# A fused attention and two-layer expert kernel: the last store's wait on VectorE, one k copy two ticks earlier, the first sums of squares behind a score

## The edit

Three things are changed. In the front, VectorE copies the k piece of tick 26 already in tick 24, behind the piece of that tick, and TensorE computes the sums of squares of the first block in tick 17, between score and transposition, where it had done so at the end of tick 16. At the end, GpSimd's code for the last scatter stands once behind the conditional steps (the slot's number comes from a new table `final`, the waits for earlier transfers from constants and a second chain of conditions), where it had stood in every branch; VectorE waits for the last scatter's completion in GpSimd's stead. GpSimd's program is given last in the block.

```diff
-        def run(eng, step, last):
-
+        def while_live(eng, n_used, do, t):
+
+            if t < STEPS:
+                with eng.If(n_used > t - 1):
+                    do(t)
+                    while_live(eng, n_used, do, t + 1)
+
+        def sure_steps(eng, step):
...
-            n_used = eng.value_load(used[0:1, 0:1], min_val=NTT, max_val=SLOTS)
-            to_the_end(eng, n_used, step, last, SURE)
+            return eng.value_load(used[0:1, 0:1], min_val=NTT, max_val=SLOTS)
+
+        def run(eng, step, last):
+
+
+            to_the_end(eng, sure_steps(eng, step), step, last, SURE)
...
@@ TensorE, front
+                if s == SS[0] + 1:
+                    sum_squares(0)
                 for j in TURN_AT.get(s, []):
                     turn_probs(j)
...
                 for c in SS_AT.get(s, []):
-                    sum_squares(c)
+                    if c:
+                        sum_squares(c)
...
@@ VectorE, front
-                if s == QK_BY_ACT - 1:
-                    for key in QK_AT.get(s, []):
-                        dst, src = evac_qk(dve, *key)
-                        dve.tensor_copy(dst, src).then_inc(s_qe, 1)
...
                 if EARLY <= s < QK_BY_ACT - 1:
-                    for key in QK_AT.get(s, []):
+                    for key in QK_AT.get(s, []) + (QK_AT.get(QK_BY_ACT - 1, []) if s == QK_BY_ACT - 3 else []):
                         dst, src = evac_qk(dve, *key)
                         dve.tensor_copy(dst, src).then_inc(s_qe, 1)
...
@@ GpSimd, end
-            def last(s):
-
-                pool.tensor_copy(idx_last[:, :], idx_scatter[:, bass.ds(s, 1)]).then_inc(s_ilast, 1)
-                pool.wait_ge(s_ilast, 1)
-                for n in range(4):
-                    pool.wait_ge(s_xg[n], 16 * len(range(n, min(s + 2 + AHEAD, SLOTS), 4)))
-                for n in range(2):
-                    pool.wait_ge(s_out[n], 16 * len(range(n, s, 2)))
-                pool.wait_ge(s_yo, s + 1)
-                pool.nop(nofuse=True)
-                pool.indirect_dma_start(out=out[:, :],
...
-            run(pool, step, last)
-            pool.wait_ge(s_last, 16)
+            def arrived(t):
+                if live(t, -AHEAD):
+                    pool.wait_ge(s_xg[(t + AHEAD) % 4], 16 * ((t + AHEAD) // 4 + 1))
+                pool.wait_ge(s_out[t % 2], 16 * ((t - 2) // 2 + 1))
+
+
+            n_used = sure_steps(pool, step)
+            s = pool.value_load(final[0:1, 0:1], min_val=NTT - 1, max_val=SLOTS - 1)
+            while_live(pool, n_used, lambda t: step(t, t % 4), SURE)
+            pool.tensor_copy(idx_last[:, :], idx_scatter[:, bass.ds(s, 1)]).then_inc(s_ilast, 1)
+            pool.wait_ge(s_ilast, 1)
+            for n in range(4):
+                pool.wait_ge(s_xg[n], 16 * len(range(n, SURE + AHEAD, 4)))
+            for n in range(2):
+                pool.wait_ge(s_out[n], 16 * len(range(n, SURE - 2, 2)))
+            while_live(pool, n_used, arrived, SURE)
+            pool.wait_ge(s_yo, s + 1)
+            pool.nop(nofuse=True)
+            pool.indirect_dma_start(out=out[:, :],
...
@@ VectorE, routing and end
+            link(dve, dve.tensor_scalar(final[:, :], incl[:, E - 1:E], float(EARLY_SLOTS - 1), None, ALU.add))
...
             run(dve, step, last)
+            dve.wait_ge(s_last, 16)
```

More of the change, by code:

```diff
@@ L301, in fused_kernel @@
         used = rx.put("used", [P, 1], i32)
+        final = rx.put("final_slot", [P, 1], i32)
         star_i = rx.put("early_expert", [P, 2], i32)
@@ L1743, in experts_pool @@
                 step(t, t % 4)
-            def last(s):
-                pool.tensor_copy(idx_last[:, :], idx_scatter[:, bass.ds(s, 1)]).then_inc(s_ilast, 1)
-                pool.wait_ge(s_ilast, 1)
-                for n in range(4):
-                    pool.wait_ge(s_xg[n], 16 * len(range(n, min(s + 2 + AHEAD, SLOTS), 4)))
-                for n in range(2):
-                    pool.wait_ge(s_out[n], 16 * len(range(n, s, 2)))
-                pool.wait_ge(s_yo, s + 1)
-                pool.nop(nofuse=True)
-                pool.indirect_dma_start(out=out[:, :],
-                                        out_offset=bass.IndirectOffsetOnAxis(ap=idx_last[:, 0:1], axis=0),
-                                        in_=yo_last[:, :], in_offset=None,
-                                        bounds_check=last_row[0], oob_is_err=False).then_inc(s_last, 16)
-            run(pool, step, last)
-            pool.wait_ge(s_last, 16)
+            def arrived(t):
[15 more added lines that the diff above has]
+            pool.indirect_dma_start(out=out[:, :],
+                                    out_offset=bass.IndirectOffsetOnAxis(ap=idx_last[:, 0:1], axis=0),
+                                    in_=yo_last[:, :], in_offset=None,
+                                    bounds_check=last_row[0], oob_is_err=False).then_inc(s_last, 16)
         def experts_pe(pe):
@@ L2155, in _ @@
                 experts_sp(sp)
[L2157 to L2160, removed]
             @block.tensor
@@ L2175, in _ @@
                 experts_dve(dve)
+            @block.gpsimd
+            def _(pool):
+                front_pool(pool)
+                experts_pool(pool)
 _INS = ['q', 'k', 'v', 'moe_w_gate', 'moe_w_val', 'moe_w_out', 'moe_rms_g', 'moe2_modality_id',
```

## The program it belongs to

```python
scores = scale * np.matmul(q, k.transpose(0, 1, 3, 2))        # 4 x 8 heads, 576 x 576, depth 64
scores = np.where(masks[None], scores, -1e9)                   # half the heads local, half strided
attn = exp(scores - max) / (sum + 1e-9);  x = attn @ v         # -> 2304 x 512
xn = x / sqrt(mean(x * x) + 1e-6) * rms_g
g = xn @ w_gate;  x2 = (g * sigmoid(g) * (xn @ w_val)) @ w_out # d_ff 1536
logits = x2 @ router_w + modality_bias[modality_id]
e_idx = argmax(logits);  gate_w = softmax(logits)[e_idx]
out[mask_e] = gate_w * (relu(x2[mask_e] @ w1[e]) @ w2[e])      # for each of 8 experts
```

## Baseline

| | before |
|---|---|
| median of three runs | 881.49 us |
| the profiled execution | 880.37 us |
| its span | 878.6 us |
| TensorE busy | 859.4 us, 98% |
| VectorE busy | 520.6 us, 59% |
| ScalarE busy | 374.3 us, 43% |
| GpSimd busy | 330.7 us, 38% |
| granted TensorE clock, mean | 0.991 |
| DMA | 103.40 MB, 118 GB/s |

### Its profile

The page is one execution under the profiler, slowest core; times in us unless marked ns, Lnnn a source line. Parts: engine busy times, 40 slices in busy tenths (PEclk is TensorE's granted clock), DMA queues, the critical chain, the costliest instruction groups (busy, mean ns, idle before and its releaser), DMA issues.

```text
span 878.6 us, 15595 instructions
## 1 busy us (share of the span) xinstructions
PE 859.4 (98%) x5233; PEld 738.0 (84%) x5242; DVE 520.6 (59%) x1400; ACT 374.3 (43%) x944; POOL 330.7 (38%) x372
## 2 busy tenths in 40 slices
PE   8989999999999999999999999999999999999995
PEld 5668898888888888899999999998888888888884
DVE  6974565333453335449787763883777447666662
ACT  6965413545454455543221132232456235555440
POOL 3835772345333443346346333070043112122221
PEclk9999999999999999999999999999999999999998
DMA  8983212222114210242121121626275646555520
GB/s 193 282 204 83 62 45 65 72 77 74 54 45 114 63 38 25 72 156 73 42 91 60 60 73 37 227 61 252 96 235 184 227 143 217 208 193 199 196 82 26
DMA packets 77517, 103.40 MB, mean 118 GB/s; under 512 B 38973, under 2 KB 43069, under 8 KB 77312
## 3 DMA queue, kind: packets, MB, share of 16 engines
q1 hardware_dynamic: 73760, 91.16, 33.5%
q0 software_dynamic: 3680, 11.28, 3.7%
HBM read 92.98 MB, written 10.22 MB: 117 GB/s over the span
## 4 chain that ended last, share of the span: by engine, by line
PE 89%; DVE 6%; POOL 2%; issue 1%; ACT 1%; DVEq 0%; POOLq 0%
PE ps L1232 32%; PE ps L1271 15%; PE ps L1790 13%; PE ps L1775 13%; PE ps L1163 3%; PE ps L1192 2%; PE ps L1173 2%; PE ps L1800 2%; PE ps L1139 2%; PE ps L649 1%; PE ps L1308 1%; DVE w_lo L2022 1%; PE ps L1301 1%; DVE w_lo L852 1%; DVE sm L1506 0%
## 5 line engine op out<-in xcount | busy, mean ns | idle before, releaser
L1024 POOL TENSOR_TENSOR sm<-sm,rinv 72x288 f32<-72x288 f32 (+1 forms) x51 | 45.6, 894 | 177.6 <-DVE rinv L1517 177.5
L1056 POOL TENSOR_TENSOR out_lo<-out_raw,out_hi 128x512 fp32r<-128x512 f32 x72 | 102.9, 1428 | 5.8
L1575 DVE SCALAR_TENSOR_TENSOR h<-h,ps 128x384 f32<-128x384 f32 x72 | 39.8, 553 | 105.5 <-ACT h L1423 104.4
L1054 POOL CAST out_hi<-out_raw 128x512 fp32r<-128x512 f32 x72 | 51.2, 712 | 133.9 <-DMA out_raw<-in_moe_w_out 133.9
L1232 PE MATMUL ps<-x_hi,val_hi 128*128 128x384 f32 x288 | 101.2, 351 | 0.0
L1232 PE MATMUL ps<-x_hi,gate_hi 128*128 128x384 f32 x288 | 100.6, 349 | 0.4 <-DVE h L1575 0.4
L1427 ACT ACTIVATE h_hi<-h 128x384 fp32r<-128x384 f32 x72 | 37.8, 525 | 141.3 <-DVE h L1581 141.3
L1232 PE MATMUL ps<-x_hi,gate_lo 128*128 128x384 f32 x288 | 97.3, 338 | 0.0
L1232 PE MATMUL ps<-x_hi,val_lo 128*128 128x384 f32 x288 | 96.5, 335 | 0.0
L1232 PE MATMUL ps<-x_lo,val_hi 128*128 128x384 f32 x288 | 96.4, 335 | 0.0
L1232 PE MATMUL ps<-x_lo,gate_hi 128*128 128x384 f32 x288 | 94.2, 337 | 0.0
(11 more groups left out here) (278 smaller groups left out, 1949.7 us busy)
## 6 DMA issues: line engine op xcount, KB each, us to landing
w_raw<-in_moe_w SPq DMA_DIRECT2D x72, 512.0 KB, 4.8
out_raw<-in_moe_w_out SPq DMA_DIRECT2D x72, 256.0 KB, 2.6
x_rows<-y_tiles SPq DMA_DIRECT2D x18, 256.0 KB, 2.6
early_w_raw<-in_moe_w SPq DMA_DIRECT2D x8, 512.0 KB, 7.1
gate_raw<-in_moe_w_gate SPq DMA_DIRECT2D x4, 768.0 KB, 8.3
val_raw<-in_moe_w_val SPq DMA_DIRECT2D x4, 768.0 KB, 10.5
qk<-in_q SPq DMA_DIRECT2D x8, 288.0 KB
qk<-in_k SPq DMA_DIRECT2D x8, 288.0 KB
```

The source lines that it names most:

```text
L1024: pool.tensor_tensor(s3, s3, rinv[0:n, i, :].unsqueeze(2).to_broadcast([n, 4, c]), ALU.mult).then_inc(s_no, 1)
L1054: pool.tensor_copy(oh[i][:, :], o_raw[i][:, :]).then_inc(s_oh, 1)
L1056: pool.tensor_tensor(ol[i][:, :], o_raw[i][:, :], oh[i][:, :].bitcast(f32), ALU.subtract).then_inc(s_ol, 1)
L1575: dve.scalar_tensor_tensor(out=hf[n % 2][:, :], in0=hf[n % 2][:, :], scalar=1.0, in1=ps[:, 0, 0:CH], op0=ALU.add, op1=ALU.mult).then_inc(s ...
```

## A guess before measuring

TensorE, busy 98% of the span, was taken to bound the kernel. The terms 2.0 + 1.6 - 0.3 + 0.5 + 0.2 = 4.0 us, of which 3.7 were taken, gave 877.8 us, range 875.8 to 880.2.

## Timing with the edit

The kernel after took 875.61 us (median of nine runs, 872.34 to 879.36), the kernel before 881.49 us (nine runs, 879.48 to 883.34).

The account below looks back on a forecast made before the run.

Parts of the forecast that it names:

- The size of the end: Last scaling to span's end: the data's way stays; who waits and the program's place move only the wake-up, 0.2 us, sign unknown.
- The place of GpSimd's program: End of the block: counted together with who waits, it can move only the wake-up, 0.2 us of unknown sign.
- The wait for the k copy: Tick 26: copied two ticks sooner, k is ready near 64.2 us, before TensorE asks at 64.63; its 2.00 us wait goes.
- The clock behind it: Behind that wait, clock 0.56 for 3.6 us: if the idle time caused this, 1.6 us go too.
- What VectorE's delay costs: Behind the moved copy VectorE's work comes about 0.6 us later; the next score may wait some 0.3 us for its mask.
- The sums of squares: Tick 17: score in front fills TensorE's 0.6 us wait for GpSimd's square, and VectorE's mask comes sooner; 0.5 us gained.

## Afterwards

### Why the prediction was wrong

**The size of the end.** The main cause of the miss is one term. The prediction said that the data's way stays and that who waits can move only the wake-up, 0.2 us of unknown sign. What it put at 0.2 us measured about 2. With the wait moved to VectorE and nothing else changed, the kernel took 878.26 us against 880.44, 1.9 us less by the ratio. The prediction did not ask what filled the 7.0 us between the end of the scatter's instruction and the end of the kernel. The rows landed 2.8 us into them (3.8 us after the scatter's start), and nearly all of the rest was a DRAIN of 3838 ns, with which GpSimd closes the block. Behind the wait it ran when everything else was over. With the wait on another engine it starts when the scatter is issued and runs beside the transfer; it then ended 2.0 us behind the landing instead of 3.9. That gives 2 of the 5.7 us, and with it alone the forecast of 877.8 us would have been 877.8 + 0.2 - 1.9 = 876.1 us, inside the stated range of 875.8 to 880.2 and 0.5 us from the measured time.

**The place of GpSimd's program.** The prediction put it into the same 0.2 us. Given last, with all else as before, the kernel took 880.15 us against 880.44, ratio 1.0001, so it is worth nothing.

**The wait for the k copy.** The prediction had the copy, made two ticks sooner, end near 64.2 us behind its neighbour, TensorE ask at 64.63, and 2.0 us go. The trace has the two copies from 62.45 to 63.68 and no wait. Right.

**The clock behind it.** It counted 1.6 us for a stretch at 0.56 of the clock, "if the idle time caused this". It did, as far as one profile of each kind shows: with matmuls that compute nothing filled into the wait and the copy left where it was, the clock stayed at 1.00 from 64 to 74 us, and without them it was 0.83, both in a kernel that was at full clock from 44 us up to the wait and in one with the same half clock near 50 us as the filled one. Seventeen profiles divide cleanly, five with a wait of 1.9 to 2.0 us and a lowered clock, twelve with 1.0 us or less and a full one. The loss of the stretch did not just move: from 74 to 84 us the clock is 1.00 in all of them. The Trainium skill, TensorE: Matmul & The Clock Gate, Part 1, says that the gate has only two levels, 1.2 and 2.4 GHz, and follows how busy TensorE has been. The trace agrees on the levels, as the lowered stretches near 47 and 67 us are at 0.50 of the full clock inside.

**What VectorE's delay costs.** It counted 0.3 us for a mask; the trace has 0.21 us at the next score, and further small waits that take TensorE's lead from 3.90 us down to 3.24 us some 7 us later. So about 0.7 us went back instead of 0.3. The copy alone brought 2.6 us by its ratio, where 2.0 + 1.6 - 0.3 = 3.3 was the sum. The masks are one reason. Another is argued only: in executions with a long stretch at half clock near 50 us TensorE comes late and the wait is shorter to begin with, 1.0 us in one such profile, so that there is less to win.

**The sums of squares.** It counted 0.5 us, the wait of 0.6 us filled. The lead at 50 us grew by 0.65 - 0.15 = 0.50 us. Alone the edit measured 1.3 us, in an interval of 0.1 to 2.5. Right as far as it can be told.

**The sum.** The terms ahead of the end (the wait, the clock, the mask, the sums of squares) add up to 2.0 + 1.6 - 0.3 + 0.5 = 3.8 us, and the whole gain less that of the moved wait is 5.7 - 1.9 = 3.8 us. That they agree so well is luck: the copy alone measured 2.6 us and the sums of squares 1.3, each uncertain by over 1 us, and in the pair of profiles TensorE brings 2.8 us.

**The spread.** The range allowed for 2.0 us below the forecast; the median lies 2.2 below. That it lies outside is itself within the noise, as the interval reaches up to 877.1 us; the miss of about 2 us at the end is not. The single runs of the kernel after go from 872.34 to 879.36 us, and they follow the granted clock: the fastest had a mean of 0.998, the slowest 0.988, and the seven between lie in the same order. The profiles show one place where this comes from. A stretch at half clock near 47 us was absent in six of the seventeen and 17 us long in one, with and without the changes to the front. Where the other runs lost their clock is not on record. This argues for looking at two or more profiles before a microsecond is given a cause.

### What to carry to other kernels

A kernel's last microseconds are made of instructions that the busy rows leave out: take the span's end, the last landing and the closing DRAIN of each engine from the trace, and see which one is last. If it is GpSimd's, as here, try to let GpSimd wait for nothing at the end (2 us here), and to put a DRAIN of its own into idle time ahead of the last scatter (the end became 1.7 us shorter). A wait of 2.0 us on TensorE cost nearly twice its length here, because some 3.3 us at half clock followed, and matmuls that compute nothing, filled into it, got that part back with the wait left where it was (1.0 to 2.8 us less).

### What the hardware showed that was not expected

GpSimd's closing DRAIN took 3838 ns whenever it began behind the last landing with no DRAIN before it, in eight profiles to the nanosecond. It took 133 ns in the same place when another had begun 9.5 us earlier. So the cost is paid once, and the scatter issued in between adds little to it. Whether it is the work of the kernel's 46 indirect DMAs that has gathered, or a cost of GpSimd's first DRAIN in the block whatever came before, is open, as no run changed the number of DMAs. Started with a transfer in flight it ended 1.9 to 2.0 us behind that landing in all five profiles without an earlier DRAIN, and within 0.2 us of the landing in the three with one; what must follow the landing is open too. The other engines' DRAINs took 7 ns (SyncE), 17 to 57 ns (VectorE), 66 or 67 ns (ScalarE) and 0.46 to 0.97 us (TensorE), and none of them set the end.
